# Experts' second products in Strassen form, with the last block of the first layer moved between them

**Trace summary.** The page is one execution under the profiler, slowest core; times in us unless marked ns, Lnnn a source line. Parts: engine busy times, 40 slices in busy tenths (PEclk is TensorE's granted clock), DMA queues, the critical chain, the costliest instruction groups (busy, mean ns, idle before and its releaser), DMA issues.

```text
span 614.3 us, 11294 instructions
## 1 busy us (share of the span) xinstructions
PE 606.5 (99%) x4342; PEld 564.8 (92%) x4342; DVE 367.2 (60%) x798; ACT 222.4 (36%) x508; POOL 279.8 (46%) x230
## 2 busy tenths in 40 slices
PE   8899999999999999999999999999999999999998
PEld 6789999999999999988989989989989989989987
DVE  6868496837738787836636536536446446446452
ACT  2668463523533554521421322332332322232210
POOL 5676953560451478962461461452353353350300
PEclk9979999999999999999999999999999999999999
DMA  8852110220120220120220110120120030010012
GB/s 257 280 171 70 69 58 13 69 68 2 70 69 2 70 69 0 69 70 1 69 69 1 70 68 1 45 94 0 34 105 1 15 117 7 0 70 1 1 51 104
DMA packets 15909, 36.92 MB, mean 60 GB/s; under 512 B 2032, under 2 KB 2544, under 8 KB 15856
## 3 DMA queue, kind: packets, MB, share of 16 engines
q1 hardware_dynamic: 15776, 36.05, 17.3%
q10 hardware_dynamic: 80, 0.15, 0.1%
HBM read 33.84 MB, written 2.36 MB: 59 GB/s over the span
## 4 chain that ended last, share of the span: by engine, by line
PE 96%; DMA 2%; DVE 1%; issue 0%; SPq 0%
PE ps L1377 31%; PE ps L1379 31%; PE ps L1378 31%; DMA k_buf<-in_k 2%; PE ps L1320 1%; PE ps L1365 1%; PE ps L1333 1%; DVE k_buf L1123 0%; PE ps L1312 0%; SPq L416 0%; SPq L409 0%; DVE v_end L1128 0%; DVE y L1114 0%; DVE prob L1126 0%; DVE ones L1118 0%
## 5 line engine op out<-in xcount | busy, mean ns | idle before, releaser
L1377 PE MATMUL ps<-xf_hi,wa_hi 128*128 128x288 f32 x672 | 200.1, 298 | 0.0
L1378 PE MATMUL ps<-xf_lo,wa_hi 128*128 128x288 f32 x672 | 198.9, 296 | 0.0
L1379 PE MATMUL ps<-xf_hi,wa_lo 128*128 128x288 f32 x672 | 198.2, 295 | 0.0
L570 POOL TENSOR_TENSOR wb_lo<-raw_b,wb_hi 128x512 fp32r<-128x512 f32 x48 | 61.1, 1305 | 180.0 <-ACT wb_hi L722 180.0
L1377 PEld LDWEIGHTS ps<-xf_hi,wa_hi 128*128 128x128 f32 x672 | 126.6, 188 | 0.9 <-ACT wa_hi L713 0.2
L1378 PEld LDWEIGHTS ps<-xf_lo,wa_hi 128*128 128x128 f32 x672 | 126.7, 189 | 0.5
L1379 PEld LDWEIGHTS ps<-xf_hi,wa_lo 128*128 128x128 f32 x672 | 127.1, 189 | 0.0
L1379 PE MATMUL ps<-wb_hi,h_lo 128*128 128x512 f32 (+1 forms) x292 | 113.0, 387 | 0.0
L1378 PE MATMUL ps<-wb_lo,h_hi 128*128 128x512 f32 (+1 forms) x292 | 113.0, 387 | 0.0
L1377 PE MATMUL ps<-wb_hi,h_hi 128*128 128x512 f32 (+1 forms) x292 | 112.8, 386 | 0.0
L1114 DVE SCALAR_TENSOR_TENSOR y<-ps,p_norm,y 128x512 f32<-128x512 f32 (+1 forms) x64 | 47.5, 742 | 103.0 <-PE ps L1379 103.0
(11 more groups left out here) (91 smaller groups left out, 765.7 us busy)
## 6 DMA issues: line engine op xcount, KB each, us to landing
raw_a<-in_wa SPq DMA_DIRECT2D x48, 256.0 KB, 3.5
raw_b<-in_wb SPq DMA_DIRECT2D x24, 512.0 KB, 4.0
q_buf<-in_q SPq DMA_DIRECT2D x8, 288.0 KB, 4.1
k_buf<-in_k SPq DMA_DIRECT2D x15, 144.0 KB, 3.7
v_loc<-in_v_near SPq DMA_DIRECT2D x4, 512.0 KB, 4.2
result<-y SPq DMA_DIRECT2D x8, 256.0 KB, 2.0
v_str<-in_v_far SPq DMA_DIRECT2D x4, 384.0 KB, 4.6
v_end<-in_v_last SPq DMA_DIRECT2D x4, 64.0 KB, 5.6
```

The costliest lines, as they stand in the source:

```text
L570: nc.gpsimd.tensor_tensor(wb_lo[:, :, cols], raw_b[:, :, cols], wb_hi[:, :, cols].bitcast(F32), ALU.subtract).then_inc(s_wb_lo, 1)
L1377: nc.tensor.matmul(dst, a_hi, b_hi, start=first, stop=False)
L1378: nc.tensor.matmul(dst, a_hi, b_lo, start=False, stop=False)
L1379: return nc.tensor.matmul(dst, a_lo, b_hi, start=False, stop=last)
```

**Timings so far.**

- time, median of 3: 611.26 us
- profiled execution, span: 614.3 us
- PE busy: 606.5 us (99%), 4342 matmuls
- DVE busy: 367.2 us (60%), 798 instructions
- ACT busy: 222.4 us (36%), 508 instructions
- POOL busy: 279.8 us (46%), 230 instructions
- chain that ended last: PE 96%, DMA 2%, DVE 1%
- idle DVE ahead of the 64 expert output tiles (L1114): 103.0 us, all waiting for PE

**Reference program.**

```python
def _attn_ref(q, k, v):                       # (2, 8, 576, 64)
    scores = scale * np.matmul(q, k.transpose(0, 1, 3, 2))
    # heads 0-3: band of 32 keys; heads 4-7: every 32nd key; then softmax
    ...
    return np.matmul(attn, v).astype(np.float32)

def _moe_ref(x, w_in, w_out):                 # 1152 tokens, 512 -> 2048 -> 512
    h = np.maximum(x @ w_in, 0.0)
    return (h * h @ w_out).astype(np.float32)

def _moe2_ref(x, domain_probs, w1, w2):       # 4 experts, 512 -> 1024 -> 512
    p = domain_probs / (domain_probs.sum(-1, keepdims=True) + 1e-09)
    out = np.zeros((N, D), dtype=np.float32)
    for e in range(E):
        h = np.maximum(x @ w1[e], 0.0)
        out += p[:, e:e + 1] * (h @ w2[e])
    return out.astype(np.float32)

def reference(**kwargs):
    ...
    x = _moe_ref(x=x, **moe_kwargs)           # x: the attention's output
    return _moe2_ref(x=x, **moe2_kwargs)
```

**Change tried.** The experts' second products (16 steps: 8 groups by 2 token halves) are done in Strassen-Winograd form too: 7 products of 2 x 12 matmuls of 288 tokens, with the weights standing and the tokens moving, so that the result is transposed. The share is applied to h ahead of the product (`weighted`). The seven products are each summed over the 8 groups in SBUF (`acc`, 7 for each token half): three of them added by DVE, four copied by ACT, which puts the old sum back in PSUM ahead of the next product. Only at the end are they combined (14 additions) and transposed back on PE (48 transposes). The experts' first products now keep their running sums in PSUM, seeded by a copy of ACT. The low halves of most of the experts' weights and of the late forms of x are made on DVE in place of POOL; POOL makes the weight sums of both matrices. The first step of expert 0 (`in_product(0)`) goes ahead of block 7's outputs, which stand between the first two first products together with the first step's second product. Steps 0 to 14 of the experts otherwise run as first products of n+1, then second product of n.

```diff
+    IN_ORDER = [M1, M5, M6, M2, M7, M3, M4]
+    OUT_ORDER = [M1, M3, M2, M5, M7, M6, M4]
...
+            def first_seed(n):
...
+                nc.scalar.activation(both(PAIR2), both(PAIR1), ACT.Copy).then_inc(s_seed1, 1)
...
+            def form_high(n, j):
...
+                nc.scalar.activation(fc_hi[k][:, :, :], h_raw[:, x_form(k), :, :], ACT.Copy).then_inc(s_fc_hi, 1)
...
+            def part_base(n, j):
...
+                nc.scalar.activation(both(part_bank(n, j)), acc[n % 2][k][:, :, :], ACT.Copy).then_inc(s_base, 1)
+
+            def keep_part(n, j):
...
+                nc.scalar.activation(acc[n % 2][k][:, :, :], both(part_bank(n, j)), ACT.Copy).then_inc(s_kept, 1)
...
-            def out_tile(t, i):
...
+            def weighted(n, q, pair):
+
+                return nc.vector.scalar_tensor_tensor(
+                    out=h_raw[:, q, :, :], in0=both(pair), scalar=0.0,
+                    in1=share_of(n, q).unsqueeze(1).to_broadcast([P, 2, HT]), op0=ALU.max, op1=ALU.mult)
...
+            def block_sum(n, q):
...
+                nc.vector.tensor_tensor(both(pair), both(pair), h_raw[:, q, :, :], ALU.add).then_inc(s_total, 1)
...
+            def block_form(n, k):
...
+                nc.vector.tensor_tensor(h_raw[:, dst, :, :], h_raw[:, a, :, :], h_raw[:, b, :, :], ALU.subtract)\
+                    .then_inc(s_tc, 1)
...
+            def form_low(n, j):
+                k = OUT_ORDER[j]
+                dve.wait_ge(s_fc_hi, FORMS * n + j + 1)
+                nc.vector.tensor_tensor(fc_lo[k][:, :, :], h_raw[:, x_form(k), :, :], fc_hi[k][:, :, :].bitcast(F32),
+                                        ALU.subtract).then_inc(s_fc_lo, 1)
...
+            def wa_low(s, k):
...
+                nc.vector.tensor_tensor(wa_lo[:, k, :, :], where[:, i, :, :], wa_hi[:, k, :, :].bitcast(F32),
+                                        ALU.subtract).then_inc(s_wa_dve, 1)
...
+            def out_low(g, k):
...
+                nc.vector.tensor_tensor(wc_lo[k][:, :, :], where[:, i, :, :], wc_hi[:, k, :, :].bitcast(F32),
+                                        ALU.subtract).then_inc(s_wc_lo, 1)
+
+            def add_part(n, j):
...
+                if n < 2:
+                    nc.vector.tensor_copy(dst, src).then_inc(s_acc, 1)
+                else:
+                    nc.vector.tensor_tensor(dst, src, dst, ALU.add).then_inc(s_acc, 1)
...
+            for n in range(2, STEPS):
...
+                block_from(n, C11)
...
+                block_sum(n, C22)
+                block_of_sum(n, C22)
+                block_sum(n, C12)
+                block_of_sum(n, C12)
+                block_from(n, C21)
...
+                form_low(n, 0)
+                block_form(n, M5)
+                block_form(n, M7)
+                form_low(n, 1)
+                block_form(n, M6)
...
+                add_part(m, 2)
+                form_low(n, 2)
+                block_form(n, M4)
...
+            add_part(m, 0)
+            combine(2, M6, M1)
...
+            combine(13, M4, M7)
+            add_part(m, 5)
+            add_part(m, 6)
+            for n in ON_VECTOR:
+                rows(n)
...
+            def out_product(n, j):
...
+                for u in range(2):
+                    d = slice(u * P, (u + 1) * P)
+                    for kt in range(2):
+                        ins = three_passes(ps[:, part_bank(n, j) + u, 0:HT], wc_hi[:, k, kt, d], wc_lo[k][:, kt, d],
+                                           fc_hi[k][:, kt, :], fc_lo[k][:, kt, :], kt == 0 and not based, kt == 1)
+                    ins.then_inc(s_part, 1)
+
+            def turn(n, slots):
...
+                    ins = nc.tensor.transpose(ps[0:THIRD, turn_bank(n), place * P:(place + 1) * P],
+                                              acc[c][k][:, place % 2, cols], ident[:, :])
...
+            for k in IN_ORDER:
+                in_product(0, k)
+            outputs_of_block(BLOCKS1 - 1)
+            for j in range(FORMS):
+                out_product(0, j)
+            for k in IN_ORDER:
+                in_product(1, k)
+            for n in range(2, STEPS):
+                for k in IN_ORDER:
+                    in_product(n, k)
+                for j in range(FORMS):
+                    out_product(n - 1, j)
```

More of the change, by code:

```diff
@@ L225, in attention_then_mlps @@
         s_p = sem("s_p")
-        s_out = sem("s_out")
         s_stored = sem("s_stored")
+        s_row = sem("s_row")
+        s_share = [sem(f"s_share{i}") for i in range(2)]
+        s_raw_c = sem("s_raw_c")
+        s_sc = sem("s_sc")
+        s_wc_hi = sem("s_wc_hi")
+        s_wc_lo = sem("s_wc_lo")
+        s_wc_first = sem("s_wc_first")
+        s_in = sem("s_in")
+        s_seed1 = sem("s_seed1")
+        s_seed2 = sem("s_seed2")
+        s_u3 = sem("s_u3")
+        s_m5 = sem("s_m5")
+        s_h11 = sem("s_h11")
+        s_h21 = sem("s_h21")
+        s_c22 = sem("s_c22")
+        s_c12 = sem("s_c12")
+        s_h22 = sem("s_h22")
+        s_h12 = sem("s_h12")
+        s_tc = sem("s_tc")
+        s_fc_hi = sem("s_fc_hi")
+        s_fc_lo = sem("s_fc_lo")
+        s_part = sem("s_part")
+        s_acc = sem("s_acc")
+        s_wa_dve = sem("s_wa_dve")
+        s_base = sem("s_base")
+        s_kept = sem("s_kept")
+        s_comb = sem("s_comb")
+        s_turn = sem("s_turn")
+        s_row_act = sem("s_row_act")
+        s_row_dve = sem("s_row_dve")
         block = ctx.enter_context(nc.Block())
@@ L315, in attention_then_mlps @@
             ORDER += [("A", t), ("B", t - 1)]
[L316 to L332, removed]
+        ORDER += [("B", BLOCKS1 - 1)]
         def wide(t):
@@ new lines, in _ @@
+            load_a(3)
+            load_b(3)
+            sp.wait_ge(s_row, 16)
+            load_share(0, 0)
+            load_share(0, 1)
+            load_a(4)
+            load_c(0)
+            load_a(5)
+            load_c(1)
+            load_a(6)
+            for e in range(1, EXPERTS):
+                load_share(e, 0)
+                load_c(2 * e)
+                load_share(e, 1)
+                load_a(MOE1_SUBS + 2 * e + 1)
+                load_c(2 * e + 1)
+                if e < EXPERTS - 1:
+                    load_a(MOE1_SUBS + 2 * e + 2)
@@ L512, in _ @@
+            for n in range(12):
+                c, half, cols, row = rows_at(n)
+                if n in ON_VECTOR:
+                    sp.wait_ge(s_row_dve, ON_VECTOR.index(n) + 1)
+                else:
+                    sp.wait_ge(s_row_act, n + 1 - sum(m < n for m in ON_VECTOR))
+                sp.dma_start(out[row:row + THIRD, :], rows_out[0:THIRD, n, :]).then_inc(s_stored, 16)
+            sp.wait_ge(s_stored, 16 * 12)
         @block.gpsimd
@@ L663, in _ @@
                         sums(s + 1, S1, S3, S2, S4)
[L664 to L679, removed]
+                    for k in range(FORMS) if s + 1 < MOE1_SUBS else IN_ORDER:
+                        wa_low(s + 1, k)
@@ L890, in _ @@
-                if t % 2 == 1 and s + 1 < SUBS:
-                    for k in range(3, FORMS):
-                        wa_high(s + 1, k)
+                after = list(range(FORMS)) if s + 1 < MOE1_SUBS else IN_ORDER
+                early = t == BLOCKS1 - 1
+                for q in (C11, C21, C22, C12):
+                    rectified(t, q)
+                    if t % 2 == 1 and q in (C22, C12) and not early:
+                        wa_high(s + 1, after[0 if q == C22 else 2])
+                    elif early and q != C11:
+                        wa_high(s + 1, after[{C21: 1, C22: 3, C12: 5}[q]])
+                    h_high(t, q)
+                    if t % 2 == 1 and q == C22 and not early:
+                        wa_high(s + 1, after[1])
+                    elif early:
+                        wa_high(s + 1, after[{C11: 0, C21: 2, C22: 4, C12: 6}[q]])
@@ new lines, in _ @@
+                if t % 2 == 1 and not early:
+                    for k in after[3:]:
+                        wa_high(s + 1, k)
+            x_high(2, M1)
+            out_high(0, 0)
+            x_high(2, M5)
+            x_high(2, M6)
+            x_high(2, M2)
+            out_high(0, 1)
+            first_seed(0)
+            x_high(2, M7)
+            x_high(2, M3)
+            fifth_product(0)
+            x_high(2, M4)
+            second_seed(0)
+            for j in range(2, FORMS):
+                out_high(0, j)
@@ L895, in _ @@
+            form_high(STEPS - 1, 6)
+            for n in range(12):
+                if n not in ON_VECTOR:
+                    rows(n)
         @block.vector
@@ new lines, in combine @@
+            def combine(step, to, other):
+                c = step // FORMS
+                n = STEPS - 2 + c
+                if step > 0:
+                    dve.wait_ge(s_comb, step)
+                for k in (to, other):
+                    j = part_order(n).index(k)
+                    if by_seed(n, j):
+                        dve.wait_ge(s_kept, kept_count(n, j))
```

(46 more changed lines are left out.)

777 lines of the change are left out of this document (612 added, 165 removed).

**Effect.** Run time stayed within half a per cent, down by 0.33%.

The changed kernel takes 610.05 us (median of 20 runs, 608.76 to 613.4) beside 612.27 us for the kernel before (median of 20, 610.66 to 615.54). The ratio is 0.9967, 95% interval 0.9953 to 0.9981: 2.0 us faster, where 5.3 us were forecast. In 14 of the 20 executions of the changed kernel the granted clock averages 0.993 to 0.997 and their median is 611.1 us, in the other six it is 0.999 and 609.0 us.

What follows compares the result with a forecast made beforehand. PE was taken to set the time, 99% busy. Sum: 611.3 - 17 + 5 + 4 + 2 + 2 = 607 us, taken as 606.0, range 598 to 616; faster 0.68, same 0.09, slower 0.23.

Steps and rivals of the forecast that it cites:

- The products: Experts' second products on PE: 864 matmuls costing 196 us replaced by 1344 costing 179 us, a gain of 17 us.
- The steady state: Experts' repeated steps: DVE fills PE's step of 22.3 us and small waits remain, an estimated 2 us in all.
- My doubt: Steady steps: DVE's 19 us a step may grow by 2 to 3 us beside POOL's work.
- The tail: End of the kernel: 5 us for transposes plus 4 us for DVE's last operations and the way out.
- the 48 transposes: End of the kernel: about 0.11 us each on PE, 5 us, all at the end.
- the 4 us for DVE's additions and the way out: Last step and after: additions and combinations exceeding PE's cover, then an addition, row copies and stores, 4 us beyond the transposes.
- The transition around block 7: Around block 7's outputs: the new order takes away the cover they gave to the forms of x, costing 2 us.
- The shave: Whole kernel: forecast lowered from the sum of 607 us to 606, as the tail may be hidden better.

**Why the prediction was wrong.**

**The products: right.** I had 17 us of gain, from 0.227 us per matmul of 512 columns and 0.133 per matmul of 288, for 864 matmuls replaced by 1344. The blocks in the two traces give 196.7 and 179.2 us, 17.5. That the eighth of the columns brings less than an eighth of the time was checked on the kernel before: with its 512-column matmuls cut in two, same columns, it took 10.8 us more.

**The steady state: mis-sized, harmlessly.** I feared that DVE would fill the step, and put 2 us on small waits. DVE's work was as estimated (238 us in 12.5 steps, 19.1 us a step of 22.4), but PE did not wait once in 280 us. My doubt rested on one row, 1.10 us in place of 0.72 beside POOL, which is the mean of three operations of 0.70, 0.92 and 1.69 us: POOL stretches single operations, and in the steady part they had room. The room is small: three more DVE operations a step made the kernel 11.3 us slower.

**The tail: the step that failed.** Main cause: of the 17.5 us that PE's shorter products freed, 11.4 went into the end. I had put 5 us on the 48 transposes, and they take 4.8. The term that failed is the 4 us for DVE's additions and the way out, which came to about 6.5: PE's waits for DVE's additions and combinations take 3.3 us, a stretch at half clock behind the longest of them, of 2.0 us, takes 1.3, and the way out from the last transpose burst takes 4.6, where it had been 2.8. With the fourteen combinations left out the kernel took 605.8 us, and the waits and the slow stretch were gone (4.6 us). But it was not only the sum of DVE's work: with a single addition moved ahead of three combinations, since it frees the PSUM pair that PE's next product needs, the kernel took 608 to 609 us, and the end came 2.6 us earlier. Half of this is the order and half the clock, as a trace with the same wait of 2.0 us and the clock at 1.00 tells. I had summed DVE's operations and not read their order, and I had no price for what a pause does to PE's clock.

**The transition around block 7, the first layer's last outputs: half of what it cost.** I had 2 us for the new order of these outputs and the experts' first product, and it took 4.0. Two waits of 0.9 us before and in the experts' first product came from DVE operations with both inputs in SBUF, which took 1.5 and 1.8 us beside POOL's sums in place of 0.46 and 0.76; with POOL's sums held the times 0.46 and 0.75 came back. About 1.4 us more were lost in the two first products that follow, and 0.3 in the second product after them. Holding POOL back until those low halves were made gained 1.3 us there and only 0.2 us in all (on the version with three additions moved, 553.4 us in place of 553.6 from block 0's second products to the end), because DVE is nearly full until 257 us (23.7 us busy of 24.0 in the two blocks before) and what is put off meets it later. I had priced the contention in the steady state, where nothing waits, and not here. The order itself was no mistake: with block 7 ahead, as before the change, the kernel took 617.4 us in the one arrangement of DVE's work that was tried, about 1.9 us of it by a clock at 0.50 behind PE's longer waits.

**The shave.** The sum came to 607, and I took 606 because the tail "may be hidden better". It was hidden worse. A cost 2 us too low in the tail, 2 too low at the transition and 1 given away, against 2 too many in the steady state, leave 3 us and more: 2.0 us faster in place of 5.3. The time itself, 610.05 us, is inside the range.

The version with three of DVE's additions moved ahead of combinations takes 607.24 us beside 612.2, ratio 0.9907 (0.9887 to 0.9926): faster than both kernels, and about as much faster than before as had been forecast for the change. What stays open is the rest of the tail: transposes in another form, and the stores, were not tried; nor was another order of DVE's work at 220 to 290 us, beyond the ones told.

**What to carry to other kernels.**

Price a Strassen step by the measured distance between starts of the small and the large matmul, and charge its whole epilogue to the end: here 17.5 us of gain met 11.4 us of it. Where an engine's operations free what the bottleneck needs next, put those first: one addition moved by three places gave about as much as the whole change (2.6 us, 1.4 of them by the clock that no longer fell, against 2.0). Before work is moved to an idle POOL, see whether DVE's operations beside it have both inputs in SBUF, and look for it at the seams of a kernel rather than in its steady part.

**What the hardware showed that was not expected.**

Beside POOL's operations, three DVE operations with two inputs in SBUF took 5.08 us in place of 2.09, and DVE operations of the same size that read PSUM and SBUF kept 0.74 us. POOL seems slowed too: five of its additions of 576 elements took 9.59 us, 1.92 each, where its 512-element ones mostly take 1.3, which would be 1.5 for 576 (an estimate by size). The Trainium skill, on the page "SBUF — State Buffer" in its section "Who interferes with whom", says that a DVE instruction with two SBUF inputs contends with a GpSimd instruction that reads SBUF, and that one with at most one SBUF input, outside the 2-port modes, does not. The traces agree, with 5.08 us against 2.09 for the first kind and 0.74 us throughout for the second.

A matmul costs some 13 ns beside its columns at the granted clock of 1.00 (2.4 GHz): 0.227 us for 512, 0.133 for 288, and 0.120 for 256 in the last tile of the kernel before. The Trainium skill, on the page "TensorE: Matmul & The Clock Gate" in its section "Wait — 56ns, not 53.3ns?", has about 2.5 ns for a warm matmul, back to back; here, with every matmul behind a weight load of its own, the measurement is 13, and it decides.

A pause of PE can cost clock on top of its own length. In the trace of the change PE waited 2.0 us near the end, and the granted clock then reads 0.50 (1.2 GHz) from 593.9 to 597.3 us: twelve matmuls of 288 columns stood 0.24 us apart in place of 0.133, which cost 1.3 us. A page's row of forty slices hardly shows this, since the last slice, of 15 us, has it as an 8 among nines; a window does. It does not follow each time. In the second trace of the same kernel it came too, as it did with more DVE work, with the second matrices' low halves on POOL, and behind a wait of 3.5 us with combinations on POOL. With POOL's sums held a little or with block 7 in its old place, the same wait of 2.0 us left the clock at 1.00, and the twelve matmuls took 1.66 us together. In the eight traces whose longest wait there is 1.1 us or less the clock never fell between the last products.
